# Running sum in fp32r parts, logits without the second turn, weight parts moved to GpSimd, half of w1 loaded late

### What is the reference?

```python
def _attn_ref(q, k, v, f_logit):
    f = 1.0 / (1.0 + np.exp(-f_logit))
    for t in range(S):
        state = f[:, :, t, :, None] * state + np.einsum('bhd,bhe->bhde', k[:, :, t], v[:, :, t])
        y[:, :, t] = np.einsum('bhd,bhde->bhe', q[:, :, t], state)

def _moe_ref(x, phi, w1, w2):
    logits = x @ phi                                # 3072 x 32
    d = np.exp(logits - logits.max(0)); d /= d.sum(0) + 1e-09
    slot_input = (d.T @ x).reshape(E, S_per_e, D)
    for e in range(E):
        slot_out[e] = np.maximum(slot_input[e] @ w1[e], 0.0) @ w2[e]
    c = np.exp(logits - logits.max(1)); c /= c.sum(1) + 1e-09
    return c @ slot_out.reshape(n_slots, D)

def _moe2_ref(x, w_in, w_out):
    h = x @ w_in
    g = np.where(h > 0.0, h, np.exp(np.minimum(h, 0.0)) - 1.0)
    return g @ w_out
```

### What does the change do?

- The running sum takes the softplus in two fp32r parts, `p_hi` and `p_lo`, in place of one fp32 operand. ScalarE computes the logarithm twice (once rounded to fp32r, once in fp32), and GpSimd subtracts the two (`trailing_p`), 128x768 for each pair of chunks. The triangle `later` is fp32r.
- The logits are made for every chunk straight as token by slot: the turned x is the stationary operand, phi (32 columns) the moving one. The copy and the turn of the slot-by-token block are gone, as is its buffer.
- On TensorE's queue the wait for the state stands at the head of the chunk, and the read of the safety flag behind the last logits.
- `turn_c` is a fp32r matmul with the identity; blocks 2 to 5 of it are spread behind the second expert layer and the product with w_in, and ScalarE copies out two of them.
- GpSimd makes all four trailing parts of w_out, where VectorE made two.
- 12 of the 24 blocks of w1 (512 KB each) are loaded behind the attention's own loads, where it was 6. The matmul for the column sums of the dispatch stands behind the dispatch product.

```diff
-    LATE = 6
+    LATE = 12
...
+    C_BANK = (0, 1, 1, 2, 1, 3)
...
+        at = [w1a_at + (N - 2) * F1 * 4]
+        p_lo = [place(f"p_lo{i}", [P, H, 2 * D], F32R, at=at) for i in range(2)]
+        ones_later = place("ones_later", [P, 2, 2 * P], at=at)
+        assert at[0] <= w1a_at + N * F1 * 4

...
                 if n % 2 == 1 and (n + 5) // 2 + 2 < NP:
-                    sp.wait_ge(p_done, (n + 5) // 2 + 1)
+                    sp.wait_ge(p_low, (n + 5) // 2 + 1)
                     load_f((n + 5) // 2 + 2)
...
             sp.wait_ge(k_scaled, N)
             for i in range(N - LATE, N):
+                if i == N - 2:
+                    sp.wait_ge(sum_done, NP + 2)
                 sp.dma_start(w1_sb[:, i, :], w1_rows[i]).then_inc(w1_late, 16)
             sp.wait_ge(row_done, N)
-            sp.wait_ge(sum_done, NP + 2)
             sp.dma_start(w_in_sb[:, 1, :], w_in_rows[:, 1, :]).then_inc(w_in_in, 16)
...
             pool.affine_select(out=ident[:], in_=ident[:], compare_op=ALU.not_equal, fill=1.0, base=0,
                                pattern=[[-1, P]], channel_multiplier=1).then_inc(ident_ok, 1)
             pool.affine_select(out=corner[:], in_=corner[:], compare_op=ALU.is_ge, fill=0.0, base=0,
                                pattern=[[1, P]], channel_multiplier=-1).then_inc(ident_ok, 1)

+            rows, splits, moves = [0], [0], [0]
+
+            def alone():
+
+                for done, count in ((row_done, rows), (p_low, splits), (x_moved, moves)):
+                    if count[0]:
+                        pool.wait_ge(done, count[0])
+
+            def trailing_p(m):
+                pool.wait_ge(p_done, m + 1)
+                if m >= 2:
+                    pool.wait_ge(sum_done, m - 1)
+                alone()
+                pool.tensor_tensor(flat(p_lo[m % 2]), flat(f_ring[m % 2]), flat(p_hi[m % 2]).bitcast(F32),
+                                   ALU.subtract).then_inc(p_low, 1)
+                splits[0] += 1
+
             def move_x(n):
                 pool.wait_ge(x_kept, n + 1)
-                pool.wait_ge(row_done, min(n + 4, N))
-                if n - 1 in staged:
-                    pool.wait_ge(x_moved, n - HEAD + 1)
+                alone()
                 pool.tensor_copy(x_sb[:, n, :], x_now[n % 2][:]).then_inc(x_moved, 1)
+                moves[0] += 1
+
+            def last_row(n):
+                pool.wait_ge(fall_done, n + 1)
+                if n % 2 == 0 and n >= 2:
+                    pool.wait_ge(decay_in[(n // 2 - 1) % 2], 16 * ((n // 2 - 1) // 2 + 1))
+                alone()
+                pool.tensor_copy(row[96:P, :, 0:D, n % 2, :],
+                                 fall[n % 2][96:P].rearrange("p (g r) d -> p r d g", r=2)).then_inc(row_done, 1)
+                rows[0] += 1

             pool.wait_ge(later_ok, 2)
             pool.wait_ge(ident_ok, 2)
             pool.wait_ge(zero_ok, 10)
+            trailing_p(0)
+            trailing_p(1)
             for n in range(N):
-                m = n // 2
-                pool.wait_ge(fall_done, n + 1)
-                if n % 2 == 0 and m >= 1:
-                    pool.wait_ge(decay_in[(m - 1) % 2], 16 * ((m - 1) // 2 + 1))
-                if n - 4 in staged:
-                    pool.wait_ge(x_moved, n - HEAD - 2)
-                pool.tensor_copy(row[96:P, :, 0:D, n % 2, :],
-                                 fall[n % 2][96:P].rearrange("p (g r) d -> p r d g", r=2)).then_inc(row_done, 1)
+                last_row(n)
+                if n == 2:
+                    trailing_p(2)
                 if n - 3 in staged:
                     move_x(n - 3)
+                if n >= 4 and n % 2 == 0 and n // 2 + 1 < NP:
+                    trailing_p(n // 2 + 1)
+                if n == N - 3:
+                    pool.wait_ge(p_low, NP)
+                    pool.sem_inc(p_low, 2)
             for n in range(N - 3, N):
                 if n in staged:
                     move_x(n)

-            pool.wait_ge(so_done, EG)
-            for i in (2, 3):
+            for i in range(4):
                 pool.wait_ge(wh_done, i + 1)
-                pool.tensor_tensor(w_lo[1][:, 4 * i - 8:4 * i - 4, :], w_raw[:, 4 * i:4 * i + 4, :],
-                                   w_hi[:, 4 * i:4 * i + 4, :].bitcast(F32), ALU.subtract).then_inc(wl_rest, 1)
+                if i == 2:
+                    pool.wait_ge(so_done, EG)
+                rows = slice(4 * i % 8, 4 * i % 8 + 4)
+                pool.tensor_tensor(w_lo[i // 2][:, rows, :], w_raw[:, 4 * i:4 * i + 4, :],
+                                   w_hi[:, 4 * i:4 * i + 4, :].bitcast(F32), ALU.subtract).then_inc(wl_done, 1)


         @block.scalar
...
-                act.activation(flat(p_ring[m % 2]), f, ACT.Ln, bias=1.0).then_inc(p_done, 1)
+                act.activation(flat(p_hi[m % 2]), f, ACT.Ln, bias=1.0).then_inc(p_high, 1)
+                act.wait_ge(p_high, m + 1)
+                act.activation(f, f, ACT.Ln, bias=1.0).then_inc(p_done, 1)

             def scales(n):
...
@@ -503,11 +538,7 @@

             def keep_xt(n):
                 act.wait_ge(xt_done, n + 1)
-                act.activation(xt_sb[n % GR][:], ps_xt, ACT.Copy).then_inc(xt_kept, 1)
-
-            def keep_lt(g):
-                act.wait_ge(lt_done, g + 1)
-                act.activation(lt_sb[g // (NQ - 1)][:], ps_lt, ACT.Copy).then_inc(lt_kept, 1)
+                act.activation(xt_sb[n % 2][:], ps_xt, ACT.Copy).then_inc(xt_kept, 1)

             act.preload_act_table_set("natural_log_exp_and_others")
...
+            act.wait_ge(disp_sum, 1)
             act.activation(parts[:], bank[5][:, 0:DM], ACT.Copy).then_inc(parts_kept, 1)
             for eg in range(EG):
                 act.wait_ge(hid_done, eg + 1)
@@ -583,6 +609,9 @@
             leading_w(1)
             act.wait_ge(g_done, 1)
             act.activation(g_two[0][:], half[0], ACT.Copy).then_inc(g_high, 1)
+            for i in (4, 5):
+                act.wait_ge(c_turned, i + 1)
+                act.activation(c_t[:, BANK * i:BANK * i + BANK], half[C_BANK[i]], ACT.Copy).then_inc(c_kept_a, 1)
...
+                dve.tensor_copy(c_t[:, BANK * i:BANK * i + BANK], half[C_BANK[i]]).then_inc(c_kept, 1)

...
             relu(3)
             keep_so(0)
-            for i in range(2, N * P // BANK):
-                keep_c(i)
             keep_so(1)
-            for i in range(2):
-                dve.wait_ge(wh_done, i + 1)
-                dve.tensor_tensor(w_lo[0][:, 4 * i:4 * i + 4, :], w_raw[:, 4 * i:4 * i + 4, :],
-                                  w_hi[:, 4 * i:4 * i + 4, :].bitcast(F32), ALU.subtract).then_inc(wl_first, 1)
+            keep_c(2)
+            keep_c(3)
             dve.wait_ge(g_high, 1)
             dve.tensor_tensor(g_two[1][:], half[0], g_two[0][:].bitcast(F32), ALU.subtract).then_inc(g_low, 1)
...

             def running_sum(j, i):

-                p = p_ring[i][:].rearrange("p h (j d) -> p j h d", j=2)
-                for half in range(2):
-                    last = pe.matmul(ps_l[half].rearrange("p (h d) -> p h d", h=H),
-                                     sub(later, half)[:, j, P * half:P * half + P],
-                                     sub(p, half)[:, j], start=j == 0, stop=j == 1)
+                for k, part in enumerate((p_hi[i], p_lo[i])):
+                    p = part[:].rearrange("p h (j d) -> p j h d", j=2)
+                    for to in range(2):
+                        last = pe.matmul(ps_l[to].rearrange("p (h d) -> p h d", h=H),
+                                         sub(later, to)[:, j, P * to:P * to + P], sub(p, to)[:, j],
+                                         start=j == 0 and k == 0, stop=j == 1 and k == 1)
                 if j == 1:
                     last.then_inc(sum_done, 1)
...
                 last.then_inc(xt_done, 1)

-            def slots_by_token():
+            def slots(r):
                 for i in range(KC):
-                    for j in range(GR):
-                        last = pe.matmul(ps_lt[NS * j:NS * j + NS], phi_sb[:, i, :], xt_sb[j][:, i, :],
-                                         start=i == 0, stop=i == KC - 1)
-                last.then_inc(lt_done, 1)
-
-            def turn_logits(t):
-                pe.transpose(ps_lg, t[:], ident[:]).then_inc(lg_done, 1)
+                    last = pe.matmul(ps_lg[:, NS * r:NS * r + NS], xt_sb[r % 2][:, i, :], phi_sb[:, i, :],
+                                     start=i == 0, stop=i == KC - 1)
+                if r == GR - 1:
+                    last.then_inc(lg_done, 1)

...
-                wait(q_ready, n + 1)
+                if first:
+                    wait(q_ready, n + 1)
                 wait(k_ready, n + 1)
                 if not first:
-                    wait(a_masked, n)
-                    wait(added, n)
+                    wait(state_ready, n)
                 wait(v_in[r], 16 * four + 16)
                 updates(r)
                 scores(r)
...
@@ -1018,32 +1044,22 @@
```

(128 more changed lines are left out.)

### What did one profiled run look like?

The page is one execution under the profiler, slowest core; times in us unless marked ns, Lnnn a source line. Parts: engine busy times, 40 slices in busy tenths (PEclk is TensorE's granted clock), DMA queues, the critical chain, the costliest instruction groups (busy, mean ns, idle before and its releaser), DMA issues.

```text
span 445.4 us, 12546 instructions
## 1 busy us (share of the span) xinstructions
PE 402.0 (90%) x5208; PEld 338.9 (76%) x5208; DVE 286.0 (64%) x543; ACT 204.9 (46%) x373; POOL 41.6 (9%) x57
## 2 busy tenths in 40 slices
PE   0788879999999959996799999999999999999995
PEld 0456657777777733342789999999999999999995
DVE  6535535656655535325997777777787777777772
ACT  3645535565644311105655544454455454555451
POOL 2311212222222000000330000000000000000000
PEclk9989989999999987999699999999999999999999
DMA  9699968999896699990000020010010001001002
GB/s 190 140 224 231 259 163 185 261 236 238 197 239 162 228 422 415 380 374 8 1 1 1 0 72 0 2 71 0 0 71 0 0 0 71 0 0 71 2 0 72
DMA packets 101565, 55.54 MB, mean 125 GB/s; under 512 B 90400, under 2 KB 95520, under 8 KB 100640
## 3 DMA queue, kind: packets, MB, share of 16 engines
q1 hardware_dynamic: 76576, 50.44, 38.4%
q10 hardware_dynamic: 24960, 4.72, 5.4%
HBM read 50.38 MB, written 4.72 MB: 124 GB/s over the span
## 4 chain that ended last, share of the span: by engine, by line
PE 87%; DVE 4%; issue 4%; ACT 3%; ACTq 0%; DVEq 0%
PE bank L1233 8%; PE xy_bank L1233 8%; PE bank L1234 7%; PE bank L1235 7%; PE xy_bank L1235 7%; PE xy_bank L1234 7%; PE bank L924 6%; PE xy_bank L972 5%; PE xy_bank L963 3%; PE bank L932 3%; PE pair_bank L945 3%; PE bank L980 3%; PE pair_bank L953 3%; PE bank L937 3%; PE bank L1212 2%
## 5 line engine op out<-in xcount | busy, mean ns | idle before, releaser
L875 DVE TENSOR_SCALAR g_e<-g_e 128x512 f32<-128x512 f32 x96 | 46.8, 488 | 44.8 <-ACT g_e L593 44.8
L1233 PE MATMUL bank<-w_hi,g_hi 128*128 128x384 f32 x192 | 65.3, 340 | 3.7 <-DVE g_lo L885 3.7
L885 DVE TENSOR_TENSOR g_lo<-g_sb,g_hi 128x512 fp32r<-128x512 f32 x96 | 65.5, 682 | 0.1
L1234 PE MATMUL bank<-w_lo,g_hi 128*128 128x384 f32 x192 | 65.5, 341 | 0.0
L1233 PE MATMUL xy_bank<-w_hi,g_hi 128*128 128x384 f32 x192 | 65.1, 339 | 0.0
L1235 PE MATMUL bank<-w_hi,g_lo 128*128 128x384 f32 x192 | 64.7, 337 | 0.0
L1235 PE MATMUL xy_bank<-w_hi,g_lo 128*128 128x384 f32 x192 | 64.6, 336 | 0.0
L1234 PE MATMUL xy_bank<-w_lo,g_hi 128*128 128x384 f32 x192 | 64.5, 336 | 0.0
L597 ACT ACTIVATE g_hi<-g_sb 128x512 fp32r<-128x512 f32 x96 | 60.1, 626 | 4.6 <-DVE g_sb L880 4.6
L593 ACT ACTIVATE g_e<-bank 128x512 f32<-128x512 f32 x48 | 28.6, 599 | 55.1 <-PE bank L1212 55.1
L593 ACT ACTIVATE g_e<-pair_bank 128x512 f32<-128x512 f32 x48 | 28.7, 597 | 47.9 <-PE pair_bank L1212 47.9
(11 more groups left out here) (155 smaller groups left out, 630.3 us busy)
## 6 DMA issues: line engine op xcount, KB each, us to landing
w_sb<-in_moe_w_dram SPq DMA_DIRECT2D x24, 512.0 KB, 5.5
w_sb<-in_moe_w_dram SPq DMA_DIRECT2D x16, 384.0 KB, 5.5
w_sb<-in_moe_w_dram SPq DMA_DIRECT2D x4, 1536.0 KB, 11.3
f_ring<-in_f_logit_dram SPq DMA_DIRECT2D x12, 384.0 KB, 5.2
v_ring<-in_v_dram ACTq DMA_DIRECT2D x24, 192.0 KB, 3.9
q_ring<-in_q_dram SPq DMA_DIRECT2D x24, 192.0 KB, 4.2
k_ring<-in_k_dram SPq DMA_DIRECT2D x24, 192.0 KB, 4.2
out_dram<-o_sb SPq DMA_DIRECT2D x6, 768.0 KB, 3.5
```

The lines of the kernel that those rows point to most:

```text
L875: dve.tensor_scalar(g_e[r][:], g_e[r][:], -1.0, 0.0, ALU.add, ALU.min).then_inc(low_done, 1)
L885: dve.tensor_tensor(g_lo[r][:], g_sb[r][:], g_hi[r][:].bitcast(F32), ALU.subtract).then_inc(lo_done, 1)
L1233: pe.matmul(o, hi, w_hi[:, fc, :], start=fc == 0, stop=False)
L1234: pe.matmul(o, hi, w_lo[fc // (FC2 // 2)][:, fc % (FC2 // 2), :], start=False, stop=False)
```

### What were the times without the change?

| | |
|---|---|
| median of 3 runs | 448.82 us (447.64 to 453.45) |
| profiled execution, own time | 447.19 us |
| its span | 445.4 us |
| granted TensorE clock, mean | 0.976 of full speed |
| busy PE / PEld | 402.0 us (90%) / 338.9 us (76%) |
| busy DVE / ACT / POOL | 286.0 us (64%) / 204.9 us (46%) / 41.6 us (9%) |
| chain that ended last | PE 87%, DVE 4%, issue 4%, ACT 3% |

### What did the forecast say?

The prediction took TensorE's own queue to bound the attention. Its terms: 448.8 - 11 (running sum) + 9 (logits) + 8 (wait for p_lo) - 4 (behind the attention), about 450.5 us; forecast 450 us, range 440 to 457.

### Faster or slower?

Slower: a run takes 3.1% more time than it did.

The changed kernel takes 464.03 us (median; 462.94 to 466.22), the kernel before 450.53 us beside it: a ratio of 1.0306, 95% interval 1.022 to 1.0391. It is slower by 3%, outside the range that was given.

What follows compares the result with a forecast made beforehand.

Steps and rivals of the forecast that it cites:

- TensorE's own work: In the attention, the fp32r running sum gives back about 11 us and logits by token cost net some 9 us more.
- The new wait: In the attention, p_lo stands behind GpSimd's staging copy of x; TensorE stalls about 0.8 us each second chunk, 8 us.
- GpSimd's price: GpSimd's subtraction that makes p_lo: 1536 columns took 3.48 us, so 768 take about 1.74 us.
- The gain behind the attention: Behind the attention, spread turns and copies, VectorE's moved weight parts, shorter logits end and moved flag read: net 4 us better.
- the term for w2: Behind the attention, later loads of w1 keep the queue full, so a microsecond of the gain may be lost to w2.
- The prediction's other side: In the attention, early copies spare TensorE waits and lighter loads shorten early stalls: near 439 us; faster by over 2%, 0.20.
- Its second reason: In the attention, lighter loads shorten TensorE's early stalls; part of the way to 439 us, no size of its own.

### Why was the prediction wrong?

The prediction said 450 us, 440 to 457, and the changed kernel took 464.03. The main cause: the trailing softplus part, p_lo, is made by GpSimd in program order behind the copy of a decay row and the staging copy of x, and TensorE needs it for the running sum. Each second chunk TensorE stands still for it. With that subtraction moved ahead of the two copies, and nothing else changed, the whole 3.1% went (445.26 us in place of 464.03; ratio to the kernel before 0.9996, interval 0.9942 to 1.0051, in place of 1.0306), and the attention ended 22.2 us sooner in the profiles.

- **TensorE's own work.** The prediction let the fp32r sum save 11 us and the logits by token add 9 us, so that the two nearly cancel. That held in the main. The sum takes 0.55 us a chunk in the chain where it took 0.85, which is 8 us over 28 calls and not 11; the logits take 0.59 us where 0.6 was said. TensorE was busy for 133.6 us in the first 160 us of the kernel before and for 131.7 us in the attention (155.4 us) with p_lo moved.
- **The new wait: right in kind, mis-sized.** This is the step that failed. The prediction took 0.8 us each second chunk, 8 us in all, because p_lo stands behind the staging copy. The runs showed 22.2 us. First, one stall is twice as long: about 1.65 us, from 17.1 us of waiting behind the start, less the 3.9 us that stay with p_lo moved, over 8 waits. In one of 1.68 us TensorE reached the sum 1.83 us after VectorE's copy of the finished chunk's x began (2.15 us before the change), p_lo was done 3.12 us after it (2.92 us had been worked out), and the matmul began 0.39 us later still, which was not counted at all. Second, the clock: behind four of the eight stalls in the loop the granted clock fell, to 0.67 to 0.85 over the next 10 to 13 us, and behind the other four it stayed at 1.00; their lengths (1.62 to 1.96 and 1.45 to 1.68 us) do not tell which. Over the attention the same 3578 records kept TensorE busy for 142.2 us in place of 131.7 us. That is 10.5 of the 22.2 us, and the prediction had no term for it. The Trainium skill, "TensorE: Matmul & The Clock Gate", What's actually happening, says that the array's clock is halved or not by how busy it has lately been; the trace agrees in kind, with 0.50 over 2 us behind one stall and 1.00 over the stretches behind others.
- **The row copy.** The prediction named the staging copy alone as what p_lo waits behind. With p_lo ahead of that copy but behind the row copy, 1.2% of loss was left (ratio 1.0122, interval from 0.9997), and with a second row buffer that took the wait for the decay load away, the kernel was as slow as ever (1.0387). So neither wait alone is the cause: p_lo stands behind two copies, each with waits of its own. Of the orders that were run, only the one with p_lo ahead of both leaves TensorE no wait for it in the loop; a second row buffer together with p_lo ahead of the staging copy was not run.
- **GpSimd's price was right.** 1.74 us were worked out for the subtraction of 768 columns, and it took 1.82 in most of the loop (1.92 on average). The Trainium skill, "GPSIMD Engine Reference", Elementwise — side-by-side cycle accounting, gives GpSimd about half of VectorE's pace for an addition of two fp32 operands; the trace before agrees for a subtraction, with 3.48 against 1.76 us for 1536 columns.
- **The gain behind the attention.** The prediction had 4 us given back by the spread turns and the shorter ends, with perhaps a microsecond lost to w2. Measured, nothing came back (286.2 against 285.6 us). Six late blocks in place of twelve, beside the moved p_lo, cut it to 280.7 us: the gain of 4.9 us is there, and the later loads had taken all of it, because w2 stands behind them in one queue. All of it lies ahead of the large loop: from the last copy of x to that loop's first matmul it is 44.7 us in place of 50.0 before, while the loop and the end behind it take about 236 us in both. So the term for w2, a microsecond, should have been over 5 us. Which of the changes behind the attention makes the gain, no run took apart.

Three small slips in its working change nothing: its terms add up to 450.8 us and not 450.5, its own times put p_lo at 97.89 us and not 97.95, and the row that it names for the sum's 0.85 us shows 0.92, while the 0.85 stand in the chain.

The prediction's other side, that p_lo never holds TensorE, that lighter loads shorten the attention's early stalls, and that the time falls to 439 us, has about the time that the kernel gives with both faults undone: 441.77 us, ratio 0.9852. Its second reason was not what did it: that kernel leaves as few blocks for after the attention as the kernel before, and its early stalls did not get shorter.

What stays open: the attention's start. With p_lo moved, the first six copies of x still come up to 5.8 us later than before (the fourth begins at 51.05 in place of 45.25 us; the seventh is level again). Part of it is the first sums, which wait for p_lo too: the very first for 13.4 us, where it waited 10.2 us for the softplus before, and a later one for 3.9 us. No run took that apart.

### What carries over to other kernels?

Before a piece of work goes to an engine that has time to spare, look at what stands ahead of it in that engine's queue and what those instructions wait for: GpSimd was busy for 17% of the span and still held TensorE up, and the order of its queue was worth 3%. A stall of TensorE in a loop can cost more than its length, so look at the clock that follows it: here the lower clock took 10.5 us and the standing still 11.7. Loads moved out of one stretch push back all that is behind them in the same queue; look for the next wait on that queue before the move is booked as free.

### What did the runs show of the hardware?

- Behind four of eight stalls of 1.45 to 1.96 us in a stream of small matmuls the granted clock fell, to 0.67 to 0.85 over the following 10 to 13 us; behind the other four it stayed at 1.00 for 8.7 us or more. It was 0.89 over the attention of the changed kernel, 0.96 with these stalls gone.
- VectorE and GpSimd slowed each other. The product of state and decay on VectorE took 358 ns before and 608 ns on average in the changed kernel: still 0.36 us in twelve of twenty, and 0.71 to 1.40 us in the eight that began while GpSimd was subtracting, each of which ended 0.2 us behind that subtraction. The row copy on GpSimd took 935 and 1280 ns, and 2.12 us where VectorE scaled q and k at the same time. The Trainium skill, "SBUF — State Buffer", Who interferes with whom, says that a VectorE instruction with two SBUF inputs contends with a GpSimd instruction that reads SBUF; these rows agree.
